# A gather placed ahead of the scatter in each GpSimd turn, one slot further on, and the third slot written out of TensorE's loop

### What is the reference?

```python
def _moe_ref(x, w_in, w_out):                 # 512 -> 2048 -> 512
    h = x @ w_in
    g = np.where(h > 0.0, h, np.exp(np.minimum(h, 0.0)) - 1.0)
    return (g @ w_out).astype(np.float32)

def _moe2_ref(x, expert_emb, tau, w1, w2):    # N, D, E, F = 1536, 512, 8, 1024
    xn = x / (np.linalg.norm(x, axis=-1, keepdims=True) + 1e-06)
    en = expert_emb / (np.linalg.norm(expert_emb, axis=-1, keepdims=True) + 1e-06)
    logits = xn @ en.T / tau
    expert_idx = np.argmax(logits, axis=1)
    probs = softmax(logits)
    gate_w = probs[np.arange(N), expert_idx]
    for e in range(E):
        mask = expert_idx == e
        h = np.maximum(x[mask] @ w1[e], 0.0)
        out[mask] = gate_w[mask, None] * (h @ w2[e])
    return out
```

### What does the change do?

A GpSimd turn `s` now waits for `transpose_x(s + 3)` (in place of `s + 2`), gathers slot `s + 4` (in place of `s + 3`) and then scatters slot `s`. Ahead of the loop, slots 0 to 3 are gathered by the tokens where they lie, with no copy to `token_in`; slot 0 is scattered behind gather 3, gathers 4 and 5 follow, and slot 1 is scattered behind gather 5. TensorE does the whole of `down(1)` before `up(2)`, with `transpose_x(2)` ahead of its last quarter; then `transpose_x(3)`, `transpose_h(2)`, `up(3)`, `transpose_x(4)`, `down(2)`, and its loop begins at slot 3. For slot 2 alone the transpose of slot 4 stands behind `up(3)` in place of ahead of it.

```diff
--- before.py
+++ after.py
@@ -669,14 +669,18 @@
             pool.wait_ge(xs_zero, 1)
 
 
-            def gather(s, token, rows=N):
-                pool.tensor_copy(token_in[:, :], token.bitcast(U32)).then_inc(t_in, 1)
-                pool.wait_ge(t_in, s + 1)
-                carry_waits(pool)
+            def gather_rows(token, rows=N):
                 pool.indirect_dma_start(
                     out=xs, out_offset=None, in_=x_rows[0:rows, :],
-                    in_offset=bass.IndirectOffsetOnAxis(ap=token_in[:, :], axis=0),
+                    in_offset=bass.IndirectOffsetOnAxis(ap=token, axis=0),
                     bounds_check=rows - 1, oob_is_err=False).then_inc(ld_x, 16)
+
+            def gather(s):
+
+                pool.tensor_copy(token_in[:, :], token_of(s).bitcast(U32)).then_inc(t_in, 1)
+                pool.wait_ge(t_in, s + (1 - AHEAD))
+                carry_waits(pool)
+                gather_rows(token_in[:, :])
 
             def token_of(s):
                 return slot_token[:, bass.ds(s, 1)]
@@ -696,31 +700,33 @@
 
             pool.wait_ge(list_ok, 1)
             pool.wait_ge(st_x, 16 * LIST_BLOCK)
-            gather(0, list_token[:, 0:1], LIST_BLOCK * TB)
+            gather_rows(list_token[:, 0:1].bitcast(U32), LIST_BLOCK * TB)
             pool.wait_ge(xs_t, 1)
-            gather(1, list_token[:, 1:2], LIST_BLOCK * TB)
-            pool.wait_ge(meta_v, 1)
+            gather_rows(list_token[:, 1:2].bitcast(U32), LIST_BLOCK * TB)
             pool.wait_ge(st_x, 16 * NB)
             pool.wait_ge(xs_t, 2)
-            gather(2, slot_token[:, 2:3])
+            pool.wait_ge(meta_v, 1)
+            gather_rows(slot_token[:, 2:3].bitcast(U32))
             pool.wait_ge(xs_t, 3)
-            gather(3, slot_token[:, 3:4])
+            gather_rows(slot_token[:, 3:4].bitcast(U32))
             scatter(0, list_token[:, 0:1])
-            pool.wait_ge(xs_t, 4)
-            gather(4, slot_token[:, 4:5])
-            scatter(1, list_token[:, 1:2])
             pool.wait_ge(tab_v, 1)
             used = pool.value_load(tab[0:1, USED, 0:1], min_val=NT, max_val=NSLOT)
+            pool.wait_ge(xs_t, 4)
+            gather(AHEAD)
+            pool.wait_ge(xs_t, 5)
+            gather(AHEAD + 1)
+            scatter(1, list_token[:, 1:2])
 
 
             with pool.Fori(FILL, NSLOT) as turn:
                 here = pool.value_load(tab[0:1, TURN, bass.ds(turn, 1)], min_val=0, max_val=NSLOT - 1)
                 with pool.If(here > 0):
                     s = pool.value_load(tab[0:1, TURN, bass.ds(turn, 1)], min_val=FILL, max_val=NSLOT - 1)
-                    with pool.If(turn < NSLOT - 1):
-                        pool.wait_ge(xs_t, s + 3)
+                    with pool.If(turn < NSLOT - 2):
+                        pool.wait_ge(xs_t, s + 4)
                         carry_waits(pool)
-                        gather(s + 3, token_of(s + 3))
+                        gather(s + 4)
                     scatter(s, token_of(s))
             pool.wait_ge(ld_x, 16 * used + 32)
             carry_waits(pool)
@@ -993,15 +999,13 @@
             def up_half(s, a, base):
                 return up_products(base, range(DC), (a,))
 
-            def up(s, midway=None):
+            def up(s):
                 run, base = run_of(pe, s)
                 pe.wait_ge(xs_ev, s + 2)
                 pe.wait_ge(h1_ev, s + 1)
                 for c in range(DC):
                     pe.wait_ge(raw_lo1, QUARTERS * run + (c + 1))
                     mm = up_products(base, (c,), range(HALVES))
-                    if midway is not None and c == DC // 2 - 1:
-                        midway()
                 mm.then_inc(h1_mm, 1)
 
             def transpose_h(s):
@@ -1059,15 +1063,19 @@
                                start=(t == 0), stop=(t == NT - 1))
             mm.then_inc(meta_mm, 1)
             pe.wait_ge(y_ev, 2)
-            down_quarter(1, 0, 0)
-            down_quarter(1, 1, 0)
+            for a in range(QUARTERS - 1):
+                down_quarter(1, a, 0)
             transpose_x(2)
-            down_quarter(1, 2, 0)
+            down_quarter(1, QUARTERS - 1, 0).then_inc(h2_mm, 1)
             pe.wait_ge(tab_v, 1)
             used = pe.value_load(tab[0:1, USED, 0:1], min_val=NT, max_val=NSLOT)
-            up(2, lambda: transpose_x(3))
-            down_quarter(1, 3, 0).then_inc(h2_mm, 1)
-            with pe.Fori(FILL, NSLOT) as s:
+            up(2)
+            transpose_x(3)
+            transpose_h(2)
+            up(3)
+            transpose_x(4)
+            down(2)
+            with pe.Fori(FILL + 1, NSLOT) as s:
                 with pe.If(s < used):
                     transpose_h(s)
                     with pe.If(s + 1 < used):
```

### What did one profiled run look like?

How to read it: one execution, slowest core, us unless ns; L and a number is a source line. 1 busy time by engine, 2 the same in 40 slices (tenths; PEclk the granted TensorE clock), 3 DMA queues, 4 the chain that set the end, 5 groups by cost and what they waited for, 6 DMA issues and landing times.

```text
span 606.5 us, 11700 instructions
## 1 busy us (share of the span) xinstructions
PE 555.9 (92%) x3820; PEld 471.5 (78%) x3821; DVE 305.7 (50%) x649; ACT 228.6 (38%) x519; POOL 116.4 (19%) x227
## 2 busy tenths in 40 slices
PE   4777979999999999999999999998798799699994
PEld 3566868889888898888888999886576688588883
DVE  3657686554444445445445367657228438522221
ACT  4543542453444434533443434441125325311110
POOL 5167575100001001000100001001212111111211
PEclk9898999999999999999999999999999999899998
DMA  8998100223310102110100710003605441310000
GB/s 181 275 273 261 35 17 11 61 62 75 86 59 23 34 3 66 32 26 13 53 1 1 275 38 19 26 29 115 249 22 186 153 159 56 139 40 25 32 17 22
DMA packets 63498, 49.22 MB, mean 81 GB/s; under 512 B 46038, under 2 KB 52182, under 8 KB 63456
## 3 DMA queue, kind: packets, MB, share of 16 engines
q1 hardware_dynamic: 61056, 42.36, 24.1%
q0 software_dynamic: 2400, 6.30, 3.1%
HBM read 43.40 MB, written 6.82 MB: 83 GB/s over the span
## 4 chain that ended last, share of the span: by engine, by line
PE 76%; DVE 6%; DMA 6%; issue 5%; ACT 4%; POOL 1%; DVEq 1%; POOLq 1%; ACTq 0%; SPq 0%
PE bank L846 22%; PE bank L988 10%; PE bank L1020 8%; PE bank L868 7%; PE bank L870 7%; PE bank L869 7%; DMA out<-y_sb,token_out 3%; PE bank L826 2%; DMA xs<-x_rows,token_in 2%; PE bank L805 2%; PE bank L884 2%; PE bank L759 2%; PE bank L814 2%; DVE el L1381 1%; PE bank L1011 1%
## 5 line engine op out<-in xcount | busy, mean ns | idle before, releaser
L1381 DVE TENSOR_SCALAR el<-el 128x512 f32<-128x512 f32 x48 | 27.5, 573 | 109.0 <-ACT el L1139 108.9
L868 PE MATMUL bank<-w_hi_parts,g_hi 128*128 128x512 f32 x192 | 79.4, 413 | 2.3 <-DVE g_lo L1388 2.2
L870 PE MATMUL bank<-w_hi_parts,g_lo 128*128 128x512 f32 x192 | 76.0, 396 | 0.0
L869 PE MATMUL bank<-w_lo_parts,g_hi 128*128 128x512 f32 x192 | 75.8, 395 | 0.0
L846 PE MATMUL bank<-x_hi,w_hi_parts 128*128 128x256 f32 x384 | 65.5, 292 | 5.4 <-POOL w_lo_parts L630 4.8
L846 PE MATMUL bank<-x_lo,w_hi_parts 128*128 128x256 f32 x384 | 62.2, 284 | 0.0
L846 PE MATMUL bank<-x_hi,w_lo_parts 128*128 128x256 f32 x384 | 62.2, 284 | 0.0
L1139 ACT ACTIVATE el<-bank 128x512 f32<-128x512 f32 x48 | 28.7, 598 | 88.0 <-PE bank L846 88.0
L624 POOL COPY kb<-kT 128x96 f32<-128x96 f32 x96 | 24.0, 293 | 190.2 <-PE bank L805 157.6
L846 PEld LDWEIGHTS bank<-x_hi,w_hi_parts 128*128 128x128 f32 x384 | 53.1, 190 | 8.7 <-POOL w_lo_parts L630 5.3
L1388 DVE TENSOR_TENSOR g_lo<-el,g_hi 128x512 fp32r<-128x512 f32 x48 | 37.5, 781 | 33.4 <-ACT g_hi L1145 33.2
(11 more groups left out here) (240 smaller groups left out, 971.3 us busy)
## 6 DMA issues: line engine op xcount, KB each, us to landing
raw<-in_moe_w SPq DMA_DIRECT2D x8, 2048.0 KB, 8.1
w_raw<-in_moe_w_in SPq DMA_DIRECT2D x8, 512.0 KB, 7.3
w_raw<-in_moe_w_out SPq DMA_DIRECT2D x8, 512.0 KB, 7.2
k_raw<-in_k SPq DMA_DIRECT2D x16, 192.0 KB, 3.5
v_raw<-in_v SPq DMA_DIRECT2D x8, 384.0 KB, 4.1
x_rows<-x SPq DMA_DIRECT2D x6, 512.0 KB, 2.8
q_raw<-in_q SPq DMA_DIRECT2D x44, 64.0 KB, 2.1
vwin<-in_v SPq DMA_DIRECT2D x32, 72.0 KB, 2.1
```

Of the source, the lines that this page charges most:

```text
L868: pe.matmul(o, r32(g_hi[n % 2][:, tok]), r32(w_hi_f), start=first, stop=False)
L869: pe.matmul(o, r32(g_hi[n % 2][:, tok]), r32(w_lo_f), start=False, stop=False)
L870: mm = pe.matmul(o, r32(g_lo[n % 2][:, tok]), r32(w_hi_f), start=False, stop=final)
L1381: dve.tensor_scalar(el[n % 2], el[n % 2], 1.0, -1.0, ALU.min, ALU.add).then_inc(e_min, 1)
```

### How fast was the old version?

| | |
|---|---|
| median of 3 runs | 614.17 us (611.93 to 615.32) |
| the profiled execution | 608.2 us, its span 606.5 us |
| TensorE busy | 555.9 us, 92% of the span |
| VectorE, ScalarE, GpSimd busy | 305.7, 228.6, 116.4 us |
| TensorE from 405 to 606 us | busy 176.01 of 201.00 us |
| chain that ended last | TensorE 76%, VectorE 6%, DMA 6%, issue 5%, ScalarE 4%, GpSimd 1% |

### Did it help?

Run time went down by 2.9%.

| | before | after |
|---|---|---|
| median | 613.05 us (607.78 to 615.32, 4 runs) | 594.6 us (594.14 to 595.31, 4 runs) |
| ratio | 1 | 0.9712 (95% interval 0.9647 to 0.9777) |
| the profiled execution | 608.2 us, its span 606.5 us | 594.43 us, its span 592.8 us |
| TensorE busy | 555.9 us | 550.9 us |
| from the routing's last product to the end | 414.1 to 606.5: 192.4 us | 414.0 to 592.8: 178.8 us |

The kernel became 2.9% faster (the interval says 2.2 to 3.5%). The two traces run alike up to 414 us; the difference of their spans, 13.7 us, lies in the expert stage, and the fastest executions of the two kernels (607.78 and 594.14 us) differ by about as much.

A forecast was written before the change was run, and what follows sets the result against it. TensorE was taken to bound the expert stage, held back by the gather. 14 us in the loop plus 5 ahead of it, less 2 at the third slot's split and 2 at the weight chain, gave 15 us: 599 us, range 594 to 607.

The forecast's parts named there:

- the gather's place binds: Expert stage: TensorE bounds it and the gather, starting only after the scatter, holds it back; six waits for rows, 14.3 us.
- the loop would win 14 us: In the loop: three waits (about 9 us), their issue gaps (1.6 us) and about 3.5 us of slow matmuls should go.
- the weight chain: Near 527 us: `y_sb` and the split of `hT` end only at about 529 us, when `down` would want them; costs 2 us.
- 5 us would be won ahead of the loop: Ahead of the loop: third to fifth slots' waits and slow matmuls go, by saved token copy and later `transpose_x(4)`; about 5 us.
- 2 us given back: Ahead of the loop: `up(2)` can't start before VectorE's split ends at 423.1 us, and gap-filling quarters have moved ahead; 2 us lost.
- a wait costs more than the wait: Products behind waits for rows: 24 matmuls take 7.33 us against 5.62 undisturbed, 1.7 us more; counted for three waits, 5 us.
- the waits come from transfers sharing the engines with the weight load: Near 468 us: the scatter took 7.38 us beside a weight load, and only then could the gather (3.22 us) start.
- strongest way to the slow side: Expert changes: gather and scatter beside a weight load, each near 7.4 us, delay `y_sb` and `hT`'s split; 618 us, slower 0.05.

### Why the prediction held, and which two terms missed

The main cause, with its number: before, between the transpose that freed `xs` and the next gather, GpSimd scattered a slot and waited for it to land. Beside a weight load that scatter took 6.4 to 7.4 us, so that TensorE stood waiting for rows. With the gather of slot `s + 4` ahead of the scatter of slot `s` the kernel fell from 613.05 to 594.6 us (ratio 0.9712, interval 0.9647 to 0.9777), and its expert stage, from the routing's last product to the end, from 192.4 to 178.8 us. GpSimd's part of the change alone brought the stage to 181.9 us. With everything else of the change kept and only the scatter put ahead of that gather again, the kernel took 608.51 us and the stage 192.0 us; 8.5 us of that loss fell on slot 6, where GpSimd's turns without a slot stood ahead of the scatter.

- **That the gather's place binds, and the gain comes from it.** Right. The forecast was 599 us, range 594 to 607; the measured 594.6 us lies just inside, at its fast end. GpSimd's part alone gave 599.15 us; TensorE's part alone gave 611.38 us, beside 611.93 us for the kernel before in the same session (ratio 1.0003, interval 0.9977 to 1.0029). That the forecast's gain of 15 us came close to the 13.7 us between the traces is in part luck: its two terms for the loop and for the part ahead of it missed by about 5 and 4 us in opposite directions.
- **That the loop would win 14 us.** Too large. The three waits for rows in the loop (1.39, 2.52 and 4.79 us), with the gaps and slow products behind them, were taken to vanish. Those of slots 7 and 10 did, but the one of slot 6 grew from 1.39 to 3.06 us, and the product behind it ran in 7.42 us against 5.9. The lead at slot 5 was 7.0 us and at the end 13.7, so the loop brought 6.7 us, where the forecast had 12 (14, less 2 for the weight chain).
- **What was overlooked there.** GpSimd's loop starts with six turns that have no slot, about 1.0 us each. Before, they stood ahead of the gather of slot 5, which landed just as TensorE came for it. The change makes that gather ahead of the loop, so TensorE gets to slot 6 sooner, and the six turns now stand ahead of slot 6's gather, which then ran beside a weight load and took 6.86 us. With these turns taken out the wait of 3.06 us was gone and the expert stage took 175.1 us in place of 178.8. The rows were there to be read: in GpSimd's timeline before, 10.59 us pass ahead of the token copy for the gather of slot 5, and about 6 us of them are these turns.

```profile
447.26 0.18 POOL L673 COPY token_in<-slot_token 128x1 uint32 x1 [10.59 <-issue]
448.31 1.06 POOL L676 DMA_INDIRECT xs<-x_rows,token_in  x1 [0.86 <-POOL token_in L673]
```

- **That 5 us would be won ahead of the loop, and 2 us given back where TensorE must wait for the third slot's split.** Too small: the lead at slot 5 was 7.0 us. The give-back was sized about right (TensorE waited 1.73 us for the split and 0.68 us for the relu). What was undersized is the win. Before, three waits of 2.09, 1.36 and 2.12 us stood there, with 0.9 us of issue and slow products behind them: `up(3)` alone took 7.40 us, against 5.88 after. These rows add to about 8 us. Behind the wait of 2.09 us TensorE also ran at a mean granted clock of 0.52 from 421.8 to 425.2 us, which cost about 1.4 us more (an estimate: seven starts 0.43 us apart in place of 0.234). The saved token copies, which the forecast named as a source of this win, brought nothing that shows: with GpSimd's part alone, which has them, waits of 1.74, 1.84 and 2.77 us remained. It was TensorE's order that took the waits of slots 2 to 4 away (with it alone, copies and all, they came to 0.56 us), and what it won was lost again in a wait of 5.79 us at slot 5. So this win needs both parts.
- **That the weight chain would be the next limit, at 2 us.** Right in place and size: TensorE waited 2.12 us for `hT_lo` at 521 us, behind the late `low_w2` and `y_sb`. What the forecast didn't name is what this chain starts from, a weight load that took 8.97 us (504.58 to 513.55 us).
- **That a wait costs more than the wait.** Right: the product after a wait of 3.06 us ran at a mean granted clock of 0.77. TensorE's timeline after the change, behind that wait:

```profile
462.46 0.63 PE L994 MATMUL bank<-w_hi_parts,xsT_hi 128*128 x1
462.89 0.63 PE L994 MATMUL bank<-w_lo_parts,xsT_hi 128*128 x1
...
466.05 0.40 PE L994 MATMUL bank<-w_hi_parts,xsT_hi 128*128 x1
466.28 0.40 PE L994 MATMUL bank<-w_lo_parts,xsT_hi 128*128 x1
```

  The starts are 0.43 us apart at the lower level (1.2 GHz) and 0.234 us at the full one (2.4 GHz; 12 starts in 2.81 us from 466.05 us on). The Trainium skill, "TensorE: Matmul & The Clock Gate", Part 1, gives 426.7 ns at the lower level for this width, with which the trace agrees, and 215.7 ns at full speed, where this trace has 0.234 us; here the measurement decides. Not every wait costs that: the product behind the 2.12 us wait took 5.87 us, the one behind 2.39 us, in the kernel without the empty turns, 7.42 us.
- **That the waits come from transfers sharing the engines with the weight load.** Partly. With the later experts' loads cut to a quarter the kernel before took 601.13 us, 8.1 us less in the expert stage; the scatters ahead of the gathers of slots 7 and 10 fell from 7.38 and 6.43 us to 3.29 and 2.68 us. A wait of 1.24 us remained at slot 10, since there `y_sb` itself comes late (VectorE does `low_w2` first), and scatter, turn and gather follow one another even undisturbed. The Trainium skill, "DMA: Bandwidth & Descriptors", Queues, rings and completion order, says that each DMA engine serves the queues it has work for in turn; that would stretch a scatter while a load is in flight, and these scatters agree.
- **The forecast's strongest way to the slow side**, that gather and scatter in flight together would delay the next `y_sb` and with it `hT`'s split, showed up twice and small. At slot 6's gather both were in flight beside a 2 MB load (the gather took 6.86 us) and VectorE waited 1.70 us for the scatter before `y_sb`; a turn earlier `y_sb` came 0.6 us after its product, when the scatter of slot 1 had landed. No wait of TensorE followed from either.

What stays open: the two traces differ by 13.7 us and the medians by 18.5. Where the other 4.7 us lie isn't shown. One thing that varies is the start: a second trace of the kernel before was 2.2 us longer, all of it before the routing's last product, with a granted clock of 0.88 in place of 0.99 between 25 and 50 us; but a changed kernel (the one without the empty turns) had the same late start, so this isn't peculiar to the kernel before. The kernel before ranged from 607.69 to 617.25 us in 19 executions, and on the whole the mean granted clock was lower in the longer ones, from 0.980 in the shortest to 0.958 in the longest; the changed one ranged from 594.14 to 595.31 us in four, at 0.987 to 0.988. No trace of an execution of 613 us or more was had, so whether such ones lose their time at the start too or in longer waits for rows isn't known, nor whether four executions show the whole range of the changed kernel. What the order in GpSimd's loop is worth where no turns without a slot stand ahead of it wasn't measured.

### What carries over to other kernels?

Where one queue owner makes both the next input's gather and the last output's scatter, the transfer that the bottleneck engine wants next goes first, with the buffer's release as its only wait; the store has a turn to spare as long as its buffer is not wanted sooner. Which slot the gather is for counts as much as where it stands in the turn (the kernel before gathered first in its turn too), so write out the sequence of transfers over several turns. Moving a gather out of a loop brings what stands at the loop's start, such as turns without work, ahead of the next gather: look for it in the idle time of an engine that was off the critical path before. And read a wait's price with the product behind it, since the two were 3.06 and 1.5 us here.

### What did the runs show of the hardware?

- A turn of GpSimd's loop that only loads one register from SBUF, compares and branches took 1.03 us (seven reads from 444.55 to 450.74 us), so six of them take about as long as a whole product of 24 matmuls of 512 columns (5.62 us).
- A TensorE wait of 2.12 us left the following product at full speed (5.87 us, granted clock 1.00) and one of 2.39 us did not (7.42 us, 0.77), so a small shift of a wait can move the time by 1.5 us more than the shift. The length of the wait doesn't decide it alone: behind one of 2.24 us (GpSimd's part alone) the product took 5.88 us, and behind one of 2.09 us (before, slot 2) the granted clock fell to 0.52 from 421.8 to 425.2 us, when TensorE had worked for 1.3 us.
- In stretches where the DMA engines were busy for 0.93 to 1.00 of the time, with a weight load in flight, scatters took 6.43, 7.28 and 7.38 us and a gather 6.86 us. Where they were busy for 0.24 to 0.41, a scatter took 2.82 us and gathers 3.22 to 3.82 us.
- The stretch from 25 to 50 us, which is the same in all these kernels, ran at a granted clock of 0.99 in one execution and of 0.92, 0.88 or 0.73 in others, and the routing's last product began at 414.1, 415.1, 416.4 and 417.2 us. Differences of 1 to 3 us between single executions can come from there.
